# Seven half-size products per block in place of eight, in three hidden matmuls of a two-layer MLP behind an attention

### What does this kernel compute?

```python
# q, k, v: (4, 8, 576, 64) float32; w_gate, w_val: (512, 1536); w_out: (1536, 512)
# w2_in: (512, 2048); w2_out: (2048, 512)
a = softmax(q @ k.T / 8 + mask) @ v     # mask: key block of 64 <= query block; sum + 1e-9
x = a.transpose(0, 2, 1, 3).reshape(2304, 512)
g = x @ w_gate
x = (g * sigmoid(g) * (x @ w_val)) @ w_out                    # layer one
h = x @ w2_in
out = where(h > 0, h, exp(minimum(h, 0)) - 1) @ w2_out        # layer two
```

### What was edited?

Chunks become 768 tokens, and hidden features are taken in pairs of blocks (256 features). For each weight matrix of 512 x 256 and each chunk, both factors are seen as 2 x 2 blocks (256 x 128 of the weights, 256 x 384 of the tokens), and the eight block products become the seven of Strassen's method in Winograd's form. GpSimd forms four sums of weight blocks; ScalarE writes the high part and GpSimd the low part of seven weight blocks. VectorE forms four sums of token blocks per chunk. The seven products go to two PSUM banks in turn; ScalarE and VectorE copy and add them to the four quarters of the hidden block. The weights are loaded, summed and split anew in every chunk, through two raw buffers of 512 KB. The output products keep their number of columns. The order of the pairs of heads in the attention changes, so that the first chunk is complete after eight pairs.

```diff
-    CH = 384
+    HC = 384
+    CH = 2 * HC
     NCH = TOK // CH
+    NP1 = FF1 // (2 * P)
+    NP2 = FF2 // (2 * P)
-    NRAW = 3
+    NRAW = 2
...
+        STEPS = ((A11, B11, 0, True), (S2, T2, 1, True), (A12, B21, 0, False), (S3, T3, 1, True),
+                 (S1, T1, 0, True), (A22, T4, 1, False), (S4, B22, 0, False))
...
+        units = [("hidden", m) for m in matrices(0)]
+        for r in range(FPAIRS):
+            if r + 1 < FPAIRS:
+                units += [("hidden", m) for m in matrices(r + 1)]
+            units.append(("out", r))
+        def w_parts(u):
+            full, slot, n = raw_of(u), Wh[slot_of(units[u][1])], sums_before(u) // 4 % 2
+            return [(full[:, 0:KD, 0:P], A11, A12 + 1), (full[:, 2:KD, P:2 * P], A22, A22 + 1),
+                    (w_sum[n][:, :, :, :].rearrange("p s k f -> p (s k) f"), S1, S4 + 1)], slot
...
             def load_unit(u):
                 at_least(sp, w_split, u - NRAW + 1)
-                sp.dma_start(raw[:, u % NRAW, :], units[u][0]).then_inc(raw_in[u % NRAW], 16)
+                sp.dma_start(raw_of(u), source(units[u])).then_inc(raw_in[u % NRAW], 16)
...
+            def sums(u, first=True, second=True):
+                tile, at = raw_of(u), sums_before(u)
...
+                    gp.wait_ge(raw_in[u % NRAW], 16 * (u // NRAW + 1))
+                    gp.tensor_tensor(to[:, 0, :, :], a21, a22, ALU.add).then_inc(w_summed, 1)
+                    gp.tensor_tensor(to[:, 2, :, :], a11, a21, ALU.subtract).then_inc(w_summed, 1)
...
+                    gp.tensor_tensor(to[:, 1, :, :], to[:, 0, :, :], a11, ALU.subtract).then_inc(w_summed, 1)
...
+                    gp.tensor_tensor(to[:, 3, :, :], a12, to[:, 1, :, :], ALU.subtract).then_inc(w_summed, 1)
+            def lo_part(u, i):
+                parts, slot = w_parts(u)
+                full, first, end = parts[i]
+                gp.wait_ge(w_hi_done, u + 1)
+                split = gp.tensor_tensor(w_factor(slot, 1, first, end), full,
+                                         w_factor(slot, 0, first, end).bitcast(FP32), ALU.subtract)
+                if i == 2:
+                    split.then_inc(w_split, 1)
...
-            for u in range(NU0 + 2, len(gate_units + mlp1_units + mlp2_units)):
+            for u in range(1, len(units)):
+                if u + 1 < len(units) and units[u + 1][0] == "hidden":
+                    sums(u + 1)
                 split_lo(u)
...
+            def product(m, i):
+                w, x, b, first = STEPS[i]
+                k, slot = x_of[m], Wh[slot_of(m)]
+                at_least(pe, w_split, unit_at["hidden", m] + 1)
+                at_least(pe, x_split, x_lo_at(x, k))
+                if i == 0:
+                    at_least(pe, taken, 5 * (m - 1) + 4)
...
+                elif i == 2:
+                    pe.wait_ge(p_copied, 2 * m + 1)
+                elif i == 3:
+                    pe.wait_ge(taken, 5 * m + 1)
...
+                for kt in range(2):
+                    hi, lo = xs_hi[:, x, kt, :], x_lo_of(x)[:, kt, :]
+                    for j, (part, moving) in enumerate(((0, hi), (1, hi), (0, lo))):
+                        last = pe.matmul(bank(m, b), slot[:, part, w, kt, :], moving,
+                                         start=first and kt == 0 and j == 0, stop=kt == 1 and j == 2,
+                                         skip_group_check=True)
+                last.then_inc(prod_done, 1)
+            def hidden(m):
+                for i in range(7):
+                    product(m, i)
...
+            for r in range(1, FPAIRS):
+                for m in matrices(r):
+                    hidden(m)
+                if not first_in_chunk(r):
+                    outs(r - 1)
+                if last_in_chunk(r):
+                    outs(r)
...
+            def hi_unit(u):
+                what, i = units[u]
+                act.wait_ge(raw_in[u % NRAW], 16 * (u // NRAW + 1))
...
+                if before_in_slot[i] is not None:
+                    act.wait_ge(prod_done, 7 * (before_in_slot[i] + 1))
+                parts, slot = w_parts(u)
+                for j, (full, first, end) in enumerate(parts):
+                    if j == 2:
+                        act.wait_ge(w_summed, sums_before(u) + 4)
+                    split = act.activation(w_factor(slot, 0, first, end), full, ACT.Copy)
+                split.then_inc(w_hi_done, 1)
+            def copy_p1(m):
+                act.wait_ge(prod_done, 7 * m + 1)
...
+                act.activation(kept[m % 2][:, 0, :], bank(m, 0), ACT.Copy).then_inc(p_copied, 1)
...
+            def take_u2(m):
+                dve.wait_ge(prod_done, 7 * m + 2)
+                dve.wait_ge(p_copied, 2 * m + 1)
+                keep = kept[m % 2]
+                dve.tensor_tensor(keep[:, 1, :], bank(m, 1), keep[:, 0, :], ALU.add).then_inc(taken, 1)
```

More of the change, by code:

```diff
@@ L278, in build_program @@
[L278 to L297, removed]
@@ new lines, in matrices, with slot_of @@
+        def matrices(r):
+            return (2 * r, 2 * r + 1) if r < PAIRS1 else (PAIRS1 + r,)
+        MATRICES = PAIRS1 + FPAIRS
+        x_of, last_of = {}, {}
+        for r in range(FPAIRS):
+            for m in matrices(r):
+                x_of[m] = chunk_of(r) + (0 if r < PAIRS1 else NCH)
+                last_of[x_of[m]] = m
+        def slot_of(m):
+            return m % 4 if m < 2 * PAIRS1 else 2 * (m % 2)
+        last_in_slot, before_in_slot = {}, {}
+        for m in range(MATRICES):
+            before_in_slot[m] = last_in_slot.get(slot_of(m))
+            last_in_slot[slot_of(m)] = m
@@ new lines, in build_program, with source @@
+        units = [("hidden", m) for m in matrices(0)]
+        for r in range(FPAIRS):
+            if r + 1 < FPAIRS:
+                units += [("hidden", m) for m in matrices(r + 1)]
+            units.append(("out", r))
+        w1_out = w_out
+        unit_at = {unit: i for i, unit in enumerate(units)}
+        def source(unit):
+            what, i = unit
+            if what == "out":
+                p = pair_of(i)
+                return (w1_out if i < PAIRS1 else w2_out)[2 * p * P:2 * (p + 1) * P, :]\
+                    .rearrange("(f p) d -> p f d", p=P)
+            if i < 2 * PAIRS1:
+                w, p = (w_gate, w_val)[i % 2], pair_of(i // 2)
+            else:
+                w, p = w2_in, pair_of(i - PAIRS1)
+            return w[:, 2 * p * P:2 * (p + 1) * P].rearrange("(k p) f -> p k f", p=P)
@@ new lines, in w_factor, with sums_before, x_lo_of, x_block @@
+        def w_factor(slot, part, first, end):
+            return slot[:, part, first:end, :, :].rearrange("p w k f -> p (w k) f")
+        def sums_before(u):
+            return 4 * sum(what == "hidden" for what, _ in units[:u])
+        def x_lo_of(x):
+            return xs_lo_b[:, x, :, :] if x < T1 else xs_lo_t[:, x - T1, :, :]
+        def x_block(i, j, k):
+            at = k % NCH * CH + j * HC
+            return X[:, 2 * i:2 * i + 2, at:at + HC]
+        def x_full(x, k):
+            if x >= T1:
+                return x_sum[:, x - T1, :, :]
+            return x_block(*{B11: (0, 0), B21: (1, 0), B22: (1, 1)}[x], k)
@@ L477, in store @@
                     sp.wait_ge(y2_sb[t], c + 1)
-                rows = out[bass.ds(c * CH, CH), :].rearrange("(t p) n -> p t n", p=P)
+                rows = out[c * CH:(c + 1) * CH, :].rearrange("(t p) n -> p t n", p=P)
                 sp.dma_start(rows, y_sb[:, :, :]).then_inc(y_free, 16)
-            with sp.Fori(0, NCH - 1) as c:
-                store(c)
+            for u in range(3, len(units)):
+                load_unit(u)
+                what, r = units[u]
+                if what == "out" and r > PAIRS1 and first_in_chunk(r):
+                    store(chunk_of(r) - 1)
             for t in range(TT):
@@ new lines, in split_lo, with first_weights @@
+            def split_lo(u):
+                if units[u][0] == "hidden":
+                    for i in range(3):
+                        lo_part(u, i)
+                    return
+                slot = Wo[units[u][1] % 2]
+                gp.wait_ge(w_hi_done, u + 1)
+                gp.tensor_tensor(slot[:, 1, :, :], raw_of(u), slot[:, 0, :, :].bitcast(FP32), ALU.subtract)\
+                    .then_inc(w_split, 1)
+            def first_weights(n):
+                if n == 1:
+                    sums(0, second=False)
+                if n == 2:
+                    sums(0, first=False)
+                    hi_part(0, 0)
+                if n == 3:
+                    hi_part(0, 1)
+                    hi_part(0, 2)
+                if n == 4:
+                    lo_part(0, 0)
+                if n == 5:
+                    lo_part(0, 1)
+                    lo_part(0, 2)
@@ new lines, in first_x @@
+            def first_x(n):
+                if n == 9:
+                    at_least(gp, x_done, 2 * KD)
+                    x_total(T1, x_block(0, 1, 0), x_block(0, 0, 0), ALU.subtract)
```

(212 more changed lines are left out.)

566 lines of the change are left out of this document (225 added, 341 removed).

### What does the profiler show before the change?

How to read it: one execution, slowest core, us unless ns; L and a number is a source line. 1 busy time by engine, 2 the same in 40 slices (tenths; PEclk the granted TensorE clock), 3 DMA queues, 4 the chain that set the end, 5 groups by cost and what they waited for, 6 DMA issues and landing times.

```text
span 1059.9 us, 15786 instructions
## 1 busy us (share of the span) xinstructions
PE 1049.1 (99%) x6102; PEld 1000.0 (94%) x6102; DVE 462.2 (44%) x933; ACT 407.2 (38%) x969; POOL 214.5 (20%) x219
## 2 busy tenths in 40 slices
PE   8999999999999999999999999999999999999998
PEld 7999999999999999999999999899999999999997
DVE  7888888542232232322322323733334333333333
ACT  7999999742221221211211234523222222222222
POOL 4678776862000000000000033710000000000000
PEclk9999999999999999999999999999999999999999
DMA  5556554442000000000000022400000000000000
GB/s 131 139 141 157 148 146 123 111 122 75 1 1 1 1 1 1 1 1 1 1 1 1 1 61 76 143 11 30 1 1 31 1 30 0 0 30 0 31 1 31
DMA packets 76161, 47.12 MB, mean 44 GB/s; under 512 B 60992, under 2 KB 60992, under 8 KB 76096
## 3 DMA queue, kind: packets, MB, share of 16 engines
q1 hardware_dynamic: 75040, 45.97, 16.2%
q10 hardware_dynamic: 1056, 0.26, 0.1%
HBM read 36.70 MB, written 4.79 MB: 39 GB/s over the span
## 4 chain that ended last, share of the span: by engine, by line
PE 93%; ACT 3%; DVE 2%; POOL 1%; issue 1%; DMA 1%; ACTq 0%; POOLq 0%; DVEq 0%
PE ps_h L732 27%; PE ps_y L808 18%; PE ps_h L827 17%; PE ps_y L755 13%; PE ps_o L671 5%; PE ps_w L660 4%; PE ps_s L647 3%; PE ps_s L649 2%; PE ps_s L648 2%; PE ps_w L605 1%; ACT probs L887 1%; DMA raw<-in_moe_w_out 1%; POOL Wv L515 0%; DVE act_t L1223 0%; PE ps_o L600 0%
## 5 line engine op out<-in xcount | busy, mean ns | idle before, releaser
L808 PE MATMUL ps_y<-Wo,Wg 128*128 128x512 f32 x648 | 161.5, 394 | 0.6 <-DVE Wg L1208 0.5
L1183 DVE TENSOR_TENSOR act_t<-ps_h,act_t 128x384 f32<-128x384 f32 x72 | 40.1, 558 | 264.4 <-ACT act_t L979 264.4
L1026 ACT ACTIVATE act_t<-ps_h 128x384 f32<-128x384 f32 x96 | 47.1, 491 | 267.5 <-PE ps_h L827 267.4
L732 PE MATMUL ps_h<-x_hi,Wg 128*128 128x384 f32 x576 | 146.3, 334 | 1.3 <-POOL Wv L515 1.3
L827 PE MATMUL ps_h<-x_hi,Wv 128*128 128x384 f32 x576 | 147.3, 336 | 0.0
L755 PE MATMUL ps_y<-u_hi,Wo 128*128 128x384 f32 x576 | 146.2, 334 | 0.1
L732 PE MATMUL ps_h<-x_hi,Wv 128*128 128x384 f32 x576 | 146.1, 334 | 0.0
L808 PEld LDWEIGHTS ps_y<-Wo,Wg 128*128 128x128 f32 x648 | 120.4, 188 | 23.5 <-DVE Wg L1208 1.6
L1223 DVE TENSOR_SCALAR act_t<-act_t 128x384 f32<-128x384 f32 x96 | 38.7, 403 | 235.0 <-ACT act_t L1026 235.0
L979 ACT ACTIVATE act_t<-ps_h 128x384 f32<-128x384 f32 x72 | 35.4, 491 | 244.6 <-PE ps_h L732 244.5
L827 PEld LDWEIGHTS ps_h<-x_hi,Wv 128*128 128x128 f32 x576 | 105.8, 188 | 6.1
(11 more groups left out here) (95 smaller groups left out, 1845.1 us busy)
## 6 DMA issues: line engine op xcount, KB each, us to landing
raw<-in_moe_w_out SPq DMA_DIRECT2D x28, 256.0 KB, 2.7
o_sum<-o_both SPq DMA_DIRECT2D x32, 144.0 KB, 2.4
rcp_cols<-rcp_rows SPq DMA_DIRECT2D x32, 144.0 KB, 3.2
k_nat<-in_k SPq DMA_DIRECT2D x32, 128.0 KB, 2.6
v_nat<-in_v SPq DMA_DIRECT2D x32, 128.0 KB, 2.8
raw<-in_moe_w_in SPq DMA_DIRECT2D x16, 256.0 KB, 3.1
q_nat<-in_q SPq DMA_DIRECT2D x30, 128.0 KB, 2.3
out<-y_sb SPq DMA_DIRECT2D x5, 768.0 KB, 3.5
```

Source lines behind the costliest of these rows:

```text
L732: last = pe.matmul(dst[:, 0:CH], in_cols(slots, part, kt, f), x, start=(kt == 0 and i == 0), stop=(kt == KD - 1 and i == 2))
L808: last = pe.matmul(ps_y[:, t * BANK:(t + 1) * BANK], g[f % NG][:, toks], w[part], start=(f == 0 and i == 0), stop=(f == NF2 - 1 and i == 2))
L1026: act.activation(act_t[f % 2][:, :], ps_h[f % NG][:, 0:CH], ACT.Exp).then_inc(e_done, 1)
L1183: dve.tensor_tensor(a, g[:, 0:CH], a, ALU.mult).then_inc(gs_done, 1)
```

### How long did it take before?

| | before |
|---|---|
| time, median of 3 runs | 1062.64 us (1062.21 to 1064.35) |
| profiled execution: time, span | 1061.67 us, 1059.9 us |
| PE busy, matmuls | 1049.1 us (99%), 6102 |
| VectorE busy | 462.2 us (44%) |
| ScalarE busy | 407.2 us (38%) |
| GpSimd busy | 214.5 us (20%) |
| DMA, all queues | 47.12 MB |

### What happened to the run time?

The edit cost 10.3% of the run time.

The kernel takes 1173.30 us after the change (median of 4 runs, 1171.06 to 1174.85) against 1062.85 us before: the ratio is 1.1035 (95% interval 1.1014 to 1.1057), 110 us slower. The profiled execution took 1173.1 us, its span is 1171.3 us.

The account below looks back on a forecast made before the run. TensorE bounds both layers before; after, GpSimd with its loads paces layer one. TensorE alone 1001 us, plus 27 us lost in layer-one pairs, plus 3 us for start and borders, gives 1031 us, 8 times in 10 between 1006 and 1058 us.

Parts of the forecast that it names:

- TensorE alone: Whole kernel: TensorE, busy 99% of the span before, would by itself end near 1001 us after the change.
- The gain: Gate, value and second-input products: 48 to 42 matmuls per 256 hidden columns and 768 tokens, saving 62 us, all on the path.
- 15.7 forecast: Layer-two pair: TensorE takes 15.7 us, GpSimd needs 13.4 us of it, and nothing is lost.
- 23.0 forecast: Layer-one pair: TensorE takes 23.0 us, against 24.5 us for GpSimd with its open loads.
- The mechanism in layer one: Layer-one pair: GpSimd's 17.3 us of work plus two open loads of 3.5 us, 24.5 us, exceeds TensorE's 23.0 us.
- the rows it was priced from: Profile before: GpSimd's subtractions took 0.87 us for 320 columns, 1.34 us for 512; sums of 256 estimated at 0.7 us.
- The forecast loss: Layer one: 18 pairs at 24.5 us against TensorE's 23.0 us lose 27 us.
- 3 us for the start, where GpSimd is late, and the chunk borders: Start and chunk borders: 3 us added in all, GpSimd being late at the start.
- The way to slower: Loads of 4.5 us and ScalarE's waiting copies cost 3.5 us per layer-one pair, some 5 us per border: about 1090 us.
- the rival: Hand-over theory of the experiments: two PSUM banks emptied by ScalarE and VectorE between products cause the stalls; no chance given.

### Why was the prediction wrong?

The prediction was 1031 us, faster; the measured time is 1173.3 us, slower. The main cause is GpSimd's preparation of the weights in every chunk, in series with its loads through two buffers: with GpSimd's sums and low parts cut to a quarter of their columns from the third pair on, and nothing else changed, the kernel took 1071.9 us, 101 us less. That is the larger part of the 172 us between the measured time and the 1001 us that the prediction gave TensorE alone. A part of the 101 us comes by way of VectorE, whose operations on two SBUF tiles became faster too.

- **The gain was read rightly.** One eighth of 2,880 matmuls at 0.173 us is 62 us. After the change a matmul of 384 tokens still takes 0.174 us where TensorE runs without waits, a layer-two pair takes 15.5 us (15.7 forecast), and with a third raw buffer a layer-one pair takes 23.0 us (23.0 forecast).
- **The mechanism in layer one was right, its size was not.** GpSimd was put at 17.3 us of work and 7 us of open loads for a pair, 24.5 us (the two add up to 24.3); it took 27.8 us. The loads were nearly right (two waits of 3.65 to 3.92 us). The work was 20.4 us, because the rows it was priced from had few VectorE operations with two SBUF inputs beside them (the low part of the activation, 0.56 us in a step of 6.24 us). With these operations cut to an eighth of their columns a pair took 24.2 us: the forecast without contention. The forecast loss, 18 pairs at 1.5 us or 27 us, comes close by luck to the 31 us that TensorE lost between the borders: only nine pairs lie there, and they lost 3.4 us each. The lag of the others was paid at the chunk borders. A third raw buffer, with which a load no longer waits for GpSimd to empty the buffer just before, gave 59.9 us: those 31 us, some 34 us in layer one's last pairs of a chunk, and some 5 us lost again in layer two.
- **The failed step is "3 us for the start, where GpSimd is late, and the chunk borders".** In the changed kernel some 140 us of the 172 show there. With the third buffer, and so with no wait left in the pairs between the borders, the kernel still took 1113.4 us, 112 us over TensorE alone, all of it at the start, in the first two pairs of a chunk and at its end. TensorE waited 15.6 and 17.6 us at two borders for the low part of the chunk's last output block. Splitting that block ahead of the next chunk's weight sums gained 15 us of the 112 on top of the third buffer, cutting GpSimd's work another 41 us, and 56 us stayed with all three. At the start GpSimd also sums and splits the first chunk's tokens, which for the later chunks VectorE sums; behind that work and its weight sums ScalarE waits 3.82 us, with copies of the attention behind it, and layer one begins at 204.3 us in place of 197.5.
- **A stalled TensorE was priced as its wait alone.** After most of these waits the matmuls ran at the lower clock for some us: 0.96 us for three in place of 0.52 us after a wait of 2.7 us. PE was busy 1032.9 us where 1049 less 62 would be 987: some 46 us of the 172 are slow matmuls, and some 128 us are additional idle time. The prediction had no term for this.
- **The way to slower was named, but too small.** It had loads of 4.5 us (they were 3.7) and ScalarE's copies held up in order by its wait for the sums. The trace shows this: ScalarE waits for the sums (2.1 us), and in other places for an output block's load (6.4 us), a copy stands behind, and TensorE waits for the copy. It had 5 us for a border, where up to 17.6 us were waited, and got 1090 us. It lay outside the stated range (1006 to 1058 us), as an unlikely case, where it belonged in the likeliest one.

That the seven products' own chain of copies between two banks would limit TensorE was the rival. Between the borders it does not: with the third buffer TensorE ran 100 us of layer one without a gap, at full clock. In the second pair of each chunk it does: with the third buffer, the output block split first and the weights nearly free, six waits of 4 to 5 us for ScalarE's copy remained, which stood behind the activation of the first pair, and the kernel took 1056.8 us, 5.5 us under the kernel before. No run took these six waits away.

### What carries over to other kernels?

Fewer matmuls are paid in the currency of the other engines: price the helper engine's whole chain for one repetition, with loads that its buffers put in series and with the operations that will run beside it, and compare it with the matmuls' time for the same repetition. Where the two come close (24.5 against 23.0 us in this forecast), price every place where the overlap breaks (start, chunk border, last step) by itself, and add the lower clock after each stall. A releaser in a list of waits may only stand behind the true one in its queue; follow the queue back one step before blaming it.

### What did the runs show of the hardware?

GpSimd and VectorE slow each other down where VectorE reads two SBUF tiles, and not where one input is in PSUM. The timeline of GpSimd in the kernel with a third raw buffer has the same four sums of 256 columns beside such operations and then alone:

```profile
305.68 1.46 POOL L600 TENSOR_TENSOR w_sum<-raw 128x256 f32<-128x256 f32 x1
307.10 1.45 POOL L601 TENSOR_TENSOR w_sum<-raw 128x256 f32<-128x256 f32 x1
...
314.39 0.74 POOL L600 TENSOR_TENSOR w_sum<-raw_c 128x256 f32<-128x256 f32 x1
315.09 0.75 POOL L601 TENSOR_TENSOR w_sum<-raw_c 128x256 f32<-128x256 f32 x1
```

That is twice the time, 1.46 against 0.74 us. VectorE pays too. Its timeline in the changed kernel has a product of two SBUF tiles beside GpSimd's low parts (2.05 us) and the same product while GpSimd is idle (0.95 us):

```profile
307.53 2.05 DVE L1443 TENSOR_TENSOR X<-X 128x768 f32<-128x768 f32 x1
...
356.36 0.95 DVE L1443 TENSOR_TENSOR X<-X 128x768 f32<-128x768 f32 x1
```

An addition of VectorE with one input in PSUM took its usual 0.56 us at 298.03 us, beside a 1024-column low part of GpSimd that took its usual 2.40 us. The Trainium skill names this contention in "GPSIMD Engine Reference", section "Specifications": GpSimd's SBUF interfaces are shared with VectorE, with contention against VectorE's instructions that have two SBUF inputs (or run in a mode with two ports); the rows above agree for two inputs.

Twice the time is no fixed price. With VectorE's operations cut to an eighth of their columns, one of 96 columns (0.26 us at its shortest) took 2.34 us: it began 0.19 us after a GpSimd operation of 2.42 us and ended 0.11 us after it.

```profile
280.25 2.34 DVE L1455 TENSOR_TENSOR X<-val,X 128x96 f32<-128x96 f32 x1
280.06 2.42 POOL L609 TENSOR_TENSOR Wh<-w_sum,Wh 128x1024 fp32r<-128x1024 f32 x1
```

After a wait of TensorE of 2.7 us alone, in the middle of dense matmuls, three matmuls of 384 tokens took 0.96 us in place of 0.52 us, for 3 us on end: the granted clock had gone to 1.2 GHz. The length of a wait alone does not tell: after one of 2.14 us, at 355.84 us, the clock was at the lower level too, and after one of 2.21 us, at 346.10 us, it stayed at the upper. Its mean over the span, as a share of the upper level, went from 1.00 to 0.945.
